# Two chained expert layers: ranks counted inside the first layer, rows kept by expert, units of 512 tokens

### Which function is being tuned?

```python
# attn_out: x * causal convolution of x*v with a generated filter, (2, 11456, 128)
x = attn_out.reshape(B * S, D)                 # 22912 rows of 128
# first layer
logits = x @ w_gate
expert_idx = np.argmax(logits, axis=1)
gate_w = softmax(logits)[np.arange(N), expert_idx]
for e in range(8):
    mask = expert_idx == e
    out[mask] = gate_w[mask, None] * (np.maximum(x[mask] @ w1[e], 0.0) @ w2[e])
# second layer, on the rows of the first, with weights of its own
eom = 1.0 / (1.0 + np.exp(-(x @ w_output_gate)))
out[mask] = gate_w[mask, None] * eom[mask, e, None] * (np.maximum(x[mask] @ w1[e], 0.0) @ w2[e])
```

### What does the change do?

The second `route` is gone. While `mixture_a` runs, each set of four tiles gets its ranks within its expert: memberships are summed over the four tiles on VectorE, over partitions and into a running total by two small matmuls into PSUM bank 4, in 14 steps that are spread over the slots of the pipeline. GpSimd scatters each row, with its destination and gate in two columns ahead of it (W = 130), to a region of its expert in DRAM (`regions`). `mixture_b` is told by the running totals which blocks of each region it has to read, and reads them as plain blocks by SyncE; the gate is applied on its output. Both mixtures work in units of 512 tokens (41 of them, then 15 of 256, which is again 97 pairs), with products 512 columns wide, one copy of the hidden layer, and each group of the second product right behind the first product of the next unit; their programs are unrolled. The weights of round b are loaded at the end of round a, over those of round a; their high and low parts are made unit by unit, by ScalarE and VectorE.

Not shown below: the helper functions on positions, the small tables, and those engine bodies of the mixtures that do as before.

```diff
+QUADS = (-(-NTOK // 256) - E) // 2
+SINGLES = PAIRS_FILLED - 2 * QUADS
+UNITS = QUADS + SINGLES
+SETS = QUADS + (SINGLES + 1) // 2
...
-W = D + 1
+W = D + 2
...
-        for tag, nq, source, target, w1, w2 in (("a", QA, token_rows, slot_rows, w1a, w2a),
-                                                ("b", Q, slot_rows, out, w1b, w2b)):
-            route(nc, sem, sb, Space(nc, behind_weights), tag, nq, bank, const, sconst, member, pick, dest,
-                  expert_at, weights, w1, w2)
-            mixture(nc, sem, sb, Space(nc, behind_weights), tag, bank, weights, const, gate_s, member, pick,
-                    dest, expert_at, source, target)
+        route(nc, sem, sb, Space(nc, behind_weights), bank, const, sconst, member, pick, dest, skip, run, expert_at_a,
+              weights, w1a, w2a)
+        filled = mixture_a(nc, sem, sb, Space(nc, behind_weights), bank, weights, next_weights, w1b, w2b, const, sconst,
+                           gate_s, pick, dest, skip, expert_at_a, run, token_rows, regions)
+        mixture_b(nc, sem, sb, Space(nc, behind_weights), bank, next_weights, const, run, expert_at_b, row_at, tail_at,
+                  filled, regions, out)
 
...
+            count_units(V, link, e8, e8i, run[:, :, nq:nq + 1])
...
+            per_expert = {k: e8[k][:, :].unsqueeze(1).broadcast_to([P, nq, E]) for k in ("more", "offset")}
+            link(V.scalar_tensor_tensor(mine, slots, 0.0, per_expert["more"], ALU.is_ge, ALU.mult))
+            link(V.tensor_tensor(shift, mine, per_expert["offset"], ALU.add))
+            link(V.tensor_tensor(slots, slots, shift, ALU.add))
...
+def count_units(V, link, e8, e8i, total):
+
+    link(V.tensor_scalar(e8i["cnt_i"][:, :].unsqueeze(2), total, 255.0, None, ALU.add))
+    link(V.tensor_scalar(e8i["pairs_i"][:, :], e8i["cnt_i"][:, :], 8, None, ALU.logical_shift_right))
+    V.tensor_copy(e8["pairs"][:, :], e8i["pairs_i"][:, :])
+    link(V.tensor_scalar(e8i["quads_i"][:, :], e8i["pairs_i"][:, :], 1, None, ALU.logical_shift_right))
+    link(V.tensor_copy(e8["quads"][:, :], e8i["quads_i"][:, :]))
+    link(V.tensor_tensor_scan(e8["quad_ends"][:, :], e8["eight1"][:, :], e8["quads"][:, :], 0.0, ALU.mult, ALU.add))
...
+def tiles_of(u):
+
+    return 4 if u < QUADS else 2
...
+def groups_of(i):
+
+    return 8 if i < QUADS else 4
...
+            sp.wait_ge(w1_staged, 2 * UNITS)
+            sp.wait_ge(w2_staged, UNITS)
+            w1_next, w2_next = next_weights
+            for k in range(E):
+                sp.dma_start(w1_next[:, k * FF:(k + 1) * FF], w1b[k]).then_inc(next_in, 16)
+                sp.dma_start(w2_next[:, k * FF:(k + 1) * FF].rearrange("p (c d) -> p c d", d=D),
+                             w2b[k].rearrange("(c p) d -> p c d", p=P)).then_inc(next_in, 16)
...
         @block.gpsimd
         def _(pool):
+            def gather(u):
+                r = u % 2
+                wait(pool, x_kept, u - 1)
                 pool.sem_inc(issued, 1)
+                for c in range(tiles_of(u)):
+                    at = first_tile(u) + c
                     nc.gpsimd.indirect_dma_start(
+                        xg[:, 4 * r + c, :], None, source,
+                        bass.IndirectOffsetOnAxis(ap=pick[:, at:at + 1].bitcast(U32), axis=0),
                     ).then_inc(rows_in[r], 16)
 
+            def scatter(m):
+                k = m % 3
+                pool.wait_ge(placed, m + 1)
                 pool.sem_inc(issued, 1)
+                for c in range(tiles_in_set(m)):
                     nc.gpsimd.indirect_dma_start(
+                        regions, bass.IndirectOffsetOnAxis(ap=place[:, k, c:c + 1].bitcast(U32), axis=0),
+                        srow[:, k, c, 0:W], None, bounds_check=NULL - 1, oob_is_err=False,
+                    ).then_inc(rows_out[k], 16)
+
+            gather(0)
+            gather(1)
+            for s, (i, g) in enumerate(SLOTS):
+                if g == 0 and i + 2 < UNITS:
+                    gather(i + 2)
+                for m in sets_at(s, 14):
+                    scatter(m)
 
...
+            def layer1(u, g):
+                r = u % 2
+                if g == 0:
+                    pe.wait_ge(x_kept, u + 1)
+                    pe.wait_ge(w1_staged, 2 * u + 2)
+                wait(pe, hid_lo, groups_before(u) + g - 3)
+                per = 8 // groups_of(u)
+                n = 512 // per
+                for h in range(per):
+                    f = g * per + h
+                    mm = product(bank[:, g % 4, h * n:(h + 1) * n], [w1s[:, r, a, f * P:(f + 1) * P] for a in range(2)],
+                                 [xt[:, r, a, 0:n] for a in range(2)], True, True)
+                mm.then_inc(hid_done, 1)
+
...
+            def rank(m, kept):
+
+                pe.wait_ge(scanned, m + 1)
+                pe.wait_ge(x_kept, kept)
+                wait(pe, rank_read, m)
+                all4 = upto[:, m % 2, :, 3]
+                pe.matmul(bank[:, 4, 0:E], sconst("below"), all4, start=True, stop=True)
+                pe.matmul(bank[:, 4, E:2 * E], sconst("ones"), all4, start=True, stop=True).then_inc(ranked, 1)
+                ranks[0] = m + 1
+
+            turn(0)
+            pe.wait_ge(gates_in, 32)
+            for s, (i, g) in enumerate(SLOTS):
+                if i < UNITS:
+                    layer1(i, g)
+                if 1 <= i <= UNITS:
+                    per = groups_of(i - 1) // groups_of(i)
+                    for k in range(g * per, (g + 1) * per):
+                        layer2(i - 1, k)
+                if g == 0 and i + 1 < UNITS:
+                    turn(i + 1)
+                if g == 1 and 0 <= i - 2 < UNITS:
+                    turn_rows(i - 2)
+                for m in sets_at(s, 9):
+                    rank(m, min(i + 2, UNITS))
 
...
+            def keep_hidden(u, g):
+                act.wait_ge(hid_done, groups_before(u) + g + 1)
+                if u:
+                    act.wait_ge(hid_read, groups_before(u - 1) + (g + 1) * (groups_of(u - 1) // groups_of(u)))
+                nc.scalar.activation(ht[:, 0, 512 * g:512 * g + 512], bank[:, g % 4, :],
+                                     ACT.Relu).then_inc(hid_hi, 1)
+
...
+                if after == 7:
+                    need(m, "z1")
+                    V.tensor_reduce(x4["zsel"], x8["z1"], AX, ALU.add).then_inc(selected, 1)
+                    V.tensor_tensor_scan(upto[:, h].rearrange("p e c -> p (e c)"), const("restart"),
+                                         member[:, h].rearrange("p e c -> p (e c)"), 0.0, ALU.mult,
+                                         ALU.add).then_inc(scanned, 1)
...
+                if after == 10:
+                    dve.wait_ge(ranked, m + 1)
+                    if m:
+                        need(m - 1, "run")
+                    mark(V.tensor_tensor(before[:, h], bank[:, 4, 0:E], run[:, :], ALU.add), m, "before")
+                    need(m, "before")
+                    mark(V.tensor_tensor(run[:, :], bank[:, 4, E:2 * E], run[:, :], ALU.add), m, "run")
...
+                if after == 14:
+                    need(m, "rank")
+                    need(m, "gate")
+                    wait(dve, rows_out[k], 64 * (m // 3))
+                    V.tensor_tensor(place[:, k, :], x4["rank"], skip[:, 4 * m:4 * m + 4], ALU.add).then_inc(placed, 1)
+
...
+def mixture_b(nc, sem, sb, stack, bank, weights, const, run, expert_at, row_at, tail_at, filled, regions, out):
...
+        @block.sync
+        def _(sp):
+            sp.wait_ge(listed, 1)
+            for e in range(E):
+                at = sp.value_load(tail_at[0:1, e:e + 1], min_val=0, max_val=NULL - 256)
+                sp.dma_start(regions[bass.ds(at, 256), :].rearrange("(c p) d -> p c d", p=P),
+                             const("padding").unsqueeze(1).broadcast_to([P, 2, W])).then_inc(tails_out, 16)
+            for k in range(3):
+                sp.wait_ge(rows_filled[k], 16 * sum(tiles_in_set(m) for m in range(k, SETS, 3)))
+            sp.wait_ge(null_out, 16)
+            sp.wait_ge(tails_out, 16 * E)
+            sp.wait_ge(listed, 2)
+            for u in range(UNITS):
+                k, n = u % 4, tiles_of(u)
+                if u >= 4:
+                    sp.wait_ge(rows_out[k], done_in(k, u - 4))
+                at = sp.value_load(row_at[0:1, u:u + 1], min_val=0, max_val=NULL if n == 2 else NULL - 512)
+                sp.dma_start(xg[:, 4 * k:4 * k + n, :],
+                             regions[bass.ds(at, n * P), :].rearrange("(c p) d -> p c d", p=P)).then_inc(rows_in[k], 16)
+
...
+        @block.gpsimd
+        def _(pool):
+            for u in range(UNITS):
+                pool.wait_ge(rows_kept, u + 1)
+                pool.sem_inc(issued, 1)
+                for c in range(tiles_of(u)):
+                    nc.gpsimd.indirect_dma_start(
+                        out, bass.IndirectOffsetOnAxis(ap=xg[:, 4 * (u % 4) + c, 0:1].bitcast(U32), axis=0),
```

(211 more changed lines are left out.)

490 lines of the change are left out of this document (341 added, 149 removed).

### Where does the old version spend its time?

One profiled execution on the slowest core, in us unless ns is written; L12 is line 12 of the kernel. 1 busy time (PEld: TensorE's weight loads), 2 busy tenths in 40 slices (PEclk: granted clock), 3 DMA queues, 4 the chain that ended last, 5 costly groups with the idle time before them and its releaser, 6 DMA issues. The chain is left out here.

```text
span 2361.7 us, 55985 instructions
## 1 busy us (share of the span) xinstructions
PE 2230.4 (94%) x15678; PEld 2075.8 (88%) x15678; DVE 1851.1 (78%) x4187; ACT 1233.8 (52%) x2380; POOL 1638.6 (69%) x1677
## 2 busy tenths in 40 slices
PE   7999999999998984899999999995789999999998
PEld 5888888888886984799999999995789999999997
DVE  3888888888887669777777777777977777777775
ACT  2111111111110226877777777774777787878775
POOL 1999999999997123267666676764127777777775
PEclk8999999999999556999999999998899999999999
DMA  3111111111110224011111111114101111111111
GB/s 105 45 53 50 47 53 50 48 52 50 53 50 25 89 111 142 11 38 38 43 40 43 41 40 43 38 43 139 26 15 42 41 42 43 40 42 43 41 42 27
DMA packets 95450, 119.44 MB, mean 51 GB/s; under 512 B 14640, under 2 KB 81203, under 8 KB 95284
## 3 DMA queue, kind: packets, MB, share of 16 engines
q1 hardware_dynamic: 76788, 81.72, 11.5%
q0 software_dynamic: 18624, 37.30, 6.3%
HBM read 82.41 MB, written 37.46 MB: 51 GB/s over the span
## 5 line engine op out<-in xcount | busy, mean ns | idle before, releaser
L322 ACT ACTIVATE uparts<-us 128x540 fp32r<-128x540 f32 x64 | 41.9, 654 | 589.2 <-PE bank L351 463.8
L1044 POOL DMA_INDIRECT out<-orow,idx x194 | 257.2, 1326 | 101.0 <-issue 56.9
L1034 POOL DMA_INDIRECT xg_a<-token_rows,pick x194 | 200.1, 1031 | 161.9 <-issue 109.5
L1010 POOL TENSOR_TENSOR w2s_a<-w_whole,w2s_a 128x1024 fp32r<-128x1024 f32 x97 | 233.6, 2409 | 110.0 <-DVE w2s_a L1186 108.8
L1034 POOL DMA_INDIRECT xg_b<-slot_rows,pick x194 | 190.4, 981 | 147.2 <-SPq L1013 80.9
L1201 DVE SCALAR_TENSOR_TENSOR ht_a<-bank,ht_a 128x512 fp32r<-128x512 f32 x388 | 249.1, 683 | 52.6 <-ACT ht_a L1162 52.6
L1201 DVE SCALAR_TENSOR_TENSOR ht_b<-bank,ht_b 128x512 fp32r<-128x512 f32 x388 | 248.7, 683 | 0.7 <-ACT ht_b L1162 0.6
L414 DVE TENSOR_TENSOR tmp<-bank,consts 90x512 f32<-90x512 f32 (+1 forms) x320 | 197.0, 616 | 51.2 <-POOL yb L498 38.2
L1077 PE MATMUL bank<-ht_a,w2s_a 128*128 128x256 f32 x776 | 228.1, 294 | 0.0
L1077 PE MATMUL bank<-ht_b,w2s_b 128*128 128x256 f32 x776 | 227.2, 293 | 0.0
L497 POOL TENSOR_TENSOR side<-tmp 90x256 f32<-90x256 f32 (+1 forms) x320 | 212.3, 664 | 18.0 <-DVE tmp L416 13.5
(11 more groups left out here) (193 smaller groups left out, 7396.6 us busy)
## 6 DMA issues: line engine op xcount, KB each, us to landing
slot_rows<-srow SPq DMA_DIRECT2D x49, 258.0 KB, 3.1
us<-xc SPq DMA_DIRECT2D x64, 180.0 KB, 2.4
vs<-vc SPq DMA_DIRECT2D x64, 180.0 KB, 2.3
xe<-xc SPq DMA_DIRECT2D x64, 180.0 KB, 2.3
token_rows<-arow SPq DMA_DIRECT2D x18, 640.0 KB, 2.9
raw_a<-w1a SPq DMA_DIRECT2D x8, 512.0 KB, 7.4
w_whole<-w2a SPq DMA_DIRECT2D x8, 512.0 KB, 7.5
raw_b<-w1b SPq DMA_DIRECT2D x8, 512.0 KB, 7.5
```

Source lines behind the costliest of these rows:

```text
L322: nc.scalar.activation(uparts[:, r, 0].rearrange("p s n -> p (s n)"), us[:, r].rearrange("p s n -> p (s n)"), ACT.Copy).then_inc(u_hi, 1)
L1010: ops.tensor_tensor(w2s[:, r, 1, :], w2_whole[:, bass.ds(at, FF)], w2s[:, r, 0, :].bitcast(F32), ALU.subtract).then_inc(w2_staged, 1)
L1034: nc.gpsimd.indirect_dma_start(xg[:, 2 * r + c, :], None, source, bass.IndirectOffsetOnAxis(ap=pick[:, 2 * g + c:2 * g + c + 1].bitcast(U3 ...
L1044: nc.gpsimd.indirect_dma_start(target, bass.IndirectOffsetOnAxis(ap=idx2[:, 2 * r + c:2 * r + c + 1].bitcast(U32), axis=0), orow[:, 2 * r ...
```

### How fast was the old version?

| | |
|---|---|
| time, median of 3 runs | 2364.37 us (2363.88 to 2365.56) |
| the profiled execution: time / its span | 2363.83 us / 2361.7 us |
| TensorE busy | 2230.4 us, 94% of the span |
| VectorE busy | 1851.1 us, 78% |
| GpSimd busy | 1638.6 us, 69% |
| ScalarE busy | 1233.8 us, 52% |
| chain that ended last, its part on TensorE | 26% of the span; the other engines 0% each |

### What happened to the run time?

New time over old: 1.226, so slower.

| | before | after |
|---|---|---|
| time, median | 2364.12 us (4 runs, 2362.46 to 2365.56) | 2898.64 us (4 runs, 2894.41 to 2901.73) |
| the profiled execution: time / its span | 2363.83 / 2361.7 us | 2894.41 / 2892.6 us |
| TensorE busy | 2230.4 us, 94% | 2282.2 us, 79% |
| TensorE's mean granted clock | 0.95 | 0.871 |

The ratio is 1.226, with a 95% interval of 1.2239 to 1.2281: the kernel became 534.5 us slower.

What follows compares the result with a forecast made beforehand. TensorE was taken to bound both mixtures. 2364 - 80 (dropped routing) - 45 (b) + 15 (a) + 8 (first route) gave about 2262 us; predicted 2260 us, 2205 to 2310 in 8 cases of 10.

Steps and rivals of the forecast that it cites:

- The second layer: In mixture b, bounded by TensorE, 512-column products were counted to save 45 us.
- Wider products: In large units, 512 columns halve the per-instruction excess: about 0.65 us each, 27 us a mixture, up to 45.
- The gap between the layers: Between a's last and b's first product, dropping the second routing leaves about 40 us, saving about 80 us.
- The first layer: In mixture a, no gain from wide products, and GpSimd's waits between scatter and gather make it 15 us slower.
- The first routing: Before mixture a, longer arithmetic in the first route adds an estimated 8 us.
- The way to the other side: In mixture a, scatter-gather chain: 3 us TensorE waiting in 41 units, 123 us, time about 2415 us; chance of slower 0.04.

### Why was the prediction wrong?

The prediction was 2260 us, faster by the dropped routing and by wider products. The kernel took 2898.64. The main cause is the ring of four buffers in the second layer, into which SyncE reads a unit's rows: with a fifth buffer (and the layer's tiles moved in SBUF to make room for it) the kernel took 2405.77 us, and 493 of the 534.5 us that it had lost were gone. Point by point:

- **The second layer (forecast: 45 us saved).** This is the step that failed. The layer went from 604.6 to 1130.7 us. The forecast argued it from the rate of TensorE alone, because TensorE was full there before, and put the wait for the rows, now read by SyncE, at nothing without a reason; it does not ask when a buffer comes free. Before, the gathered rows were done with as soon as they were transposed and their destination copied out (two halves of `xg` sufficed). The change keeps destination and gate in the buffer until the scatter has landed, more than a step later, and wants the next rows a step ahead: of four buffers there was nothing to spare. One turn (VectorE multiplies a unit by its gate, GpSimd scatters it, the scatter lands, SyncE reads into the freed buffer, TensorE turns and multiplies the new rows) took 22.2 us a unit on average, against 12.67 with eight buffers. In the turn of 2001 to 2024 us TensorE stood idle for 7.2 us before the new rows, and from there to the next gate multiplication 2.8 us more passed than with eight buffers, at the lower clock that such a pause left behind it. The trace of before could not show this chain; the program of the change held it.
- **Wider products (forecast: 0.65 us a unit, 27 us for a layer, up to 45).** The mechanism was right. At full clock 512 columns stand 0.2265 us apart where two times 256 took 0.239, 0.6 us for the 48 of a unit, or 25 us for 41 units. (The forecast's own figures, half of the 12 ns between 119 and 107 for each of 96 products, give 0.58 and not 0.65.) The 45 us that it counted for b is the end of its range at which the excess vanishes, and it does not. The gain was spent at once: one group of the first product now stands between two units' second products, where all of them stood before, and TensorE waits 0.6 us for ScalarE to empty their one bank. With eight row buffers a large unit of b took 12.67 us, more than the 12.37 of two pairs before. With the four transpositions of the next unit's rows moved into that wait it took 12.21.
- **The small units.** The forecast has no term for them. With eight row buffers one of the 15 small units of b took 7.9 us, where a pair took 6.2. The wait of TensorE that recurs there is for VectorE's part in making the unit's `w2s`, 10.9 us over 14 units; what else they lose stays open.
- **The gap between the layers (forecast: 80 us saved, b 40 us behind a).** Right in size: it went from 122.6 to 48.2 us. The path was another in part. The forecast had the tail blocks written beside the transfer of the weights. In the trace the last weights were issued at 1715.2 us, some 8 us before they landed; the second layer's first instruction starts at 1729.1, and then came the tail blocks (1730.3 to 1740.5), the first read (landed at 1744.2) and the first product (1746.8), one behind the other.
- **The first layer (forecast: 15 us slower).** Right in direction, too small: +61 us. The chain named there, scatter before gather on GpSimd, is real, but in the small units: with the gather issued ahead of the scatter (and eight row buffers) the kernel became 12.7 us faster. The wait for the bank took another 0.46 us in each of its 41 large units, 19 us. With both mended a large unit took 12.92 us, as two pairs did before; the layer is still 30.7 us longer, and that lies in its small units (9.2 us against the 6.46 of a pair). Its cause stays open.
- **The first routing (forecast: 8 us more).** The stretch up to the first product grew by 14.5 us; 10 of them are TensorE's wait for the first one-hot tile, which went from 30.2 to 40.2 us.
- **The way to the other side.** A slower kernel, at about 2415 us, was put down to a chain through GpSimd's scatters in the first layer. Such a chain it was, but in the second layer, and closed by a buffer instead of the order of GpSimd's program.

With eight buffers, the gathers ahead and the transpositions moved the kernel took 2352.55 us, 0.5% under the kernel before: the 74 us of the gap, less what the longer first routing and the small units of both layers take back.

### What carries over to other kernels?

Before a ring of buffers is called deep enough, write down for one buffer when it is filled, who is its last reader, and how many steps later that reader is done; where a scatter reads its row numbers from a column of the buffer, as here, the program has to hold the whole buffer until that scatter has landed (copying the column out, as the kernel before did, was not tried here). When all engines and the DMA engines are far from full and a wait recurs once a step with nearly the same length, follow it from engine to engine until it returns to its start, and add one buffer as the experiment: here one more took 493 us away and three further ones 4 more, so the depth was it. A reordering that shortens the work between two uses of one PSUM bank needs the copy out of that bank to fit into what is left: here 0.59 us on ScalarE, of which TensorE waited 0.6 us in each large unit until other work stood in the gap.

### What did the runs show of the hardware?

At full clock the starts of two products (each with a weight load of its own) stand 0.1195 us apart with 256 columns and 0.2265 us with 512, while 256 and 512 cycles of 2.4 GHz are 0.107 and 0.213: the excess is 13 ns in both cases, so it goes by the instruction and not by the column. At the lower clock products of 256 columns stood 0.21 to 0.22 us apart, 256 cycles of 1.2 GHz, with no excess to be seen. The Trainium skill ("TensorE: Matmul & The Clock Gate", section "Back-to-back issue gap") gives 262 and 518 cycles at full clock, 109 and 216 ns, for a single matmul. Here each took about 10 ns more. The same section has 131 ns as the sustained rate for 512 columns; no run here shows it.

A scatter of 128 rows landed 2.2 us after its issue in the median, and the read of a 260 KB block 2.8 us after. The Trainium skill ("DMA: Bandwidth & Descriptors", section "Anatomy of one DMA — SWDGE (gpsimd) path") has a fixed cost of about 2.0 us and 436 GB/s behind it, for DMAs issued by GpSimd; an estimate from that page for the block is 2.6 us. The block is issued by SyncE, and its 2.8 us are near that. In each turn of the ring of four buffers two such latencies lay one behind the other. In the turn of 2001 to 2024 us they and the 3.9 us from the first to the last of the four scatters' issues were some 8.6 of the 11.0 us from the gate multiplication to the transposition.

GpSimd's scatters into `out` became shorter, 983 ns in the mean where they had been 1326 ns; no run shows what shortened them.
